# The opening of an attention stage: order of loads, exponential table, zero products on TensorE, and the first pair's order of work

## The diff under test

The first key block is loaded before anything is waited for, the first query blocks after the first of two zeroings, then the weights, then the second pair's. ScalarE does one exponential of a single zero first. TensorE does 44 products of a zero tile into a bank of `psO` that nothing reads before it is overwritten. VectorE copies the weights' high part and makes the first group's reciprocals before the third group's maxima. In the first pair, TensorE makes the next pair's first scores before its own first two units of transposes.

```diff
+WARM = 44
...
+        warm = sb("warm", [1, 2], F32)
...
+        still = sb("still", [P, P], BF16, a)
...
+        warm_zero = sem("warm_zero")
...
+            load_k(0, 0)
+            sp.wait_ge(bd_zero, 1)
+            load_q(0, 0)
+            load_weights(0)
+            load_k(1, 1)
             sp.wait_ge(bd_zero, 2)
-            for t in range(2):
-                load_k(t, t)
-                load_q(t, t)
-            load_weights(0)
+            load_q(1, 1)
...
+            pool.memset(still[:], 0.0).then_inc(warm_zero, 1)
+            pool.memset(warm[:], 0.0).then_inc(warm_zero, 1)
...
+            act.wait_ge(warm_zero, 2)
+            act.activation(warm[:, 1:2], warm[:, 0:1], ACT.Exp)
             act.wait_ge(consts, NCONST)
             for g in range(NG):
                 exps(0, 0, g)
...
-            for g in range(NG):
+            for g in range(2):
                 for b in GROUPS[g]:
                     maximum(0, 0, g, b)
-            for g in range(NG):
+            split_weights(0)
+            reciprocals(0, 0, 0)
+            for b in GROUPS[2]:
+                maximum(0, 0, 2, b)
+            for g in range(1, NG):
                 reciprocals(0, 0, g)
-            split_weights(0)
...
             def pair(n, t):
+                if isinstance(n, int) and n == 0:
+
+                    scores_ready(n + 1, 1 - t)
+                    scores(n + 1, 1 - t, 0)
                 transposes(n, t, 0)
                 transposes(n, t, 1)
-                scores_ready(n + 1, 1 - t)
-                scores(n + 1, 1 - t, 0)
+                if not (isinstance(n, int) and n == 0):
+                    scores_ready(n + 1, 1 - t)
+                    scores(n + 1, 1 - t, 0)
                 transposes(n, t, 2)
                 transposes(n, t, 3)
...
+            pe.wait_ge(warm_zero, 1)
+            for _ in range(WARM):
+                pe.matmul(psO[:, 1, 0:P], still[:], still[:], start=True, stop=True)
             scores_ready(0, 0)
             for g in range(NG):
                 scores(0, 0, g)
```

## The computation

```python
# q, k, v: (4, 8, 576, 64) float32
block = 64
scores = scale * np.matmul(q, k.transpose(0, 1, 3, 2))
mask = (pos[:, None] // block) >= (pos[None, :] // block)
scores = np.where(mask, scores, -1000000000.0)
scores = scores - np.max(scores, axis=-1, keepdims=True)
attn = np.exp(scores)
attn = attn / (np.sum(attn, axis=-1, keepdims=True) + 1e-09)
attn_out = np.matmul(attn, v)
# x = attn_out as 2304 tokens of 512
h = np.maximum(np.maximum(x @ w1, x @ w2), x @ w3)   # 768 wide
x = h @ w_out
# routed: if x @ w_skip > 0, expert = argmax(x @ w_gate) of 8, out = x + gate * (relu(x @ w1[e]) @ w2[e])
```

## The kernel as it stood

| what | value |
|---|---|
| time, median of 3 runs | 640.29 us (639.25 to 640.82) |
| the profiled execution's own time | 638.95 us |
| its span | 636.9 us |
| mean granted TensorE clock | 0.976 |
| TensorE (PE) busy | 580.7 us, 91% of the span |
| VectorE (DVE) busy | 399.1 us, 63% |
| ScalarE (ACT) busy | 241.3 us, 38% |
| GpSimd (POOL) busy | 258.6 us, 41% |

### Its profile

The page is one execution under the profiler, slowest core; times in us unless marked ns, Lnnn a source line. Parts: engine busy times, 40 slices in busy tenths (PEclk is TensorE's granted clock), DMA queues, the critical chain, the costliest instruction groups (busy, mean ns, idle before and its releaser), DMA issues.

```text
span 636.9 us, 11609 instructions
## 1 busy us (share of the span) xinstructions
PE 580.7 (91%) x3350; PEld 492.5 (77%) x3350; DVE 399.1 (63%) x1093; ACT 241.3 (38%) x593; POOL 258.6 (41%) x301
## 2 busy tenths in 40 slices
PE   3799999999997999999999999999999826999994
PEld 1566767667677898998999999999899714777773
DVE  3666666576674212587388388387488466489992
ACT  1657657566573112112112112112121224377661
POOL 2675665756653210122032022122032225177885
PEclk9999999999998999999999999999999967999997
DMA  5134243342420401000100100200205203988710
GB/s 154 44 107 137 80 132 110 101 139 80 128 75 1 160 0 67 35 0 35 66 1 35 66 0 0 99 0 0 100 0 224 108 34 131 343 316 331 287 45 17
DMA packets 42456, 60.33 MB, mean 95 GB/s; under 512 B 25709, under 2 KB 29933, under 8 KB 39232
## 3 DMA queue, kind: packets, MB, share of 16 engines
q1 hardware_dynamic: 40576, 57.60, 26.6%
q0 software_dynamic: 1856, 2.44, 1.3%
HBM read 50.36 MB, written 11.44 MB: 97 GB/s over the span
## 4 chain that ended last, share of the span: by engine, by line
PE 81%; issue 5%; DVE 5%; ACT 5%; DMA 3%; DVEq 1%; SPq 0%; POOL 0%; POOLq 0%; ACTq 0%
PE psS L1252 35%; PE psS L1115 9%; PE psT L1292 8%; PE psO L1145 7%; PE psT L1333 6%; PE psS L1333 6%; PE psT L1167 5%; PE psS L1292 4%; ACT prob L661 2%; DVE nmax L836 2%; ACT PT L677 1%; PE psS L1328 1%; PE psT L1322 1%; DMA qbd<-qT 1%; DMA token_list<-meta,row_idx 1%
## 5 line engine op out<-in xcount | busy, mean ns | idle before, releaser
L1252 PE MATMUL psS<-xsH,WH 128*128 128x384 f32 x432 | 146.5, 339 | 4.6 <-DVE xsL L887 3.2
L1252 PE MATMUL psS<-xsH,WL 128*128 128x384 f32 x432 | 145.2, 336 | 0.0
L1252 PE MATMUL psS<-xsL,WH 128*128 128x384 f32 x432 | 145.2, 336 | 0.0
L575 POOL TENSOR_TENSOR hL<-hmax,hH 128x384 fp32r<-128x384 f32 x36 | 43.8, 1217 | 207.6 <-ACT hH L724 207.6
L896 DVE SCALAR_TENSOR_TENSOR dot_junk<-xo,w9b 128x512 bf16<-128x512 f32 x135 | 104.9, 833 | 0.0
L1115 PE MATMUL psS<-kd,qbd 128*128 128x512 f32 (+7 forms) x320 | 92.6, 422 | 11.2 <-DMA qbd<-qT 8.8
L525 POOL TENSOR_SCALAR prob<-prob,rinv 128x576 f32<-128x576 f32 (+2 forms) x144 | 78.5, 563 | 47.7 <-DVE rinv L831 47.7
L836 DVE TENSOR_REDUCE nmax<-psS 128x1 f32<-128x576 f32 (+2 forms) x144 | 64.2, 485 | 48.2 <-PE psS L1115 46.5
L661 ACT ACTIVATE prob<-psS,nmax 128x576 f32<-128x576 f32 (+2 forms) x144 | 74.4, 533 | 44.1 <-DVE nmax L836 44.1
L1252 PEld LDWEIGHTS psS<-xsH,WH 128*128 128x128 f32 x432 | 81.6, 189 | 5.6 <-POOL WL L530 3.4
L1115 PEld LDWEIGHTS psS<-kd,qbd 128*128 128x128 f32 x320 | 54.3, 194 | 35.7 <-issue 25.4
(11 more groups left out here) (153 smaller groups left out, 844.4 us busy)
## 6 DMA issues: line engine op xcount, KB each, us to landing
raw<-wexp SPq DMA_DIRECT2D x24, 1024.0 KB, 6.1
wst<-wpack SPq DMA_DIRECT2D x16, 384.0 KB, 4.2
kraw<-kT SPq DMA_DIRECT2D x16, 288.0 KB, 3.4
qbd<-qT SPq DMA_DIRECT2D x32, 144.0 KB, 3.6
out<-xo SPq DMA_DIRECT2D x18, 256.0 KB, 2.0
x_rows<-xo SPq DMA_DIRECT2D x18, 256.0 KB, 2.2
vd<-v_main SPq DMA_DIRECT2D x16, 256.0 KB, 3.0
w9b<-w SPq DMA_DIRECT2D x1, 2304.0 KB, 8.9
```

The costliest lines, as they stand in the source:

```text
L1252: last = pe.matmul(psS[:, m, 0:TB], w_up(wb, m, kc, j), xb[:, kc, :], start=(kc == 0 and r == 0), stop=(kc == DC - 1 and r == 2))
```

## Timing with the edit

New time over old: 0.9863, so faster.

| | median | runs |
|---|---|---|
| before, beside it | 639.77 us | 638.88 to 640.82, 4 |
| changed | 630.47 us | 630.3 to 632.82, 4 |
| ratio | 0.9863 | 95% interval 0.9834 to 0.9891 |

In the runs further down two stand far outside the others, one of the kernel before (685.57 us) and one with both old orders of work (1529.23 us), and the ratios leave them out. The profiled execution of the changed kernel took 630.37 us with a span of 628.4 us, 8.5 us less than the 636.9 us of before.

A forecast was written before the change was run, and what follows sets the result against it. The attention stage's serial start was taken as the bound, its gain kept behind a busy TensorE. Loads 1.7, zero products 2.0, table 1.28 and order 2.3 us, with GpSimd perhaps capping, were summed to 6.8 us: 633.5 us, between 631.5 and 636.5.

The forecast's parts named there:

- fixed shift: Behind the first pair: TensorE is busy nearly all of each 11.5 us period, so everything behind keeps the earlier start.
- Loads issued earlier: Start of attention: first key and query loads issued about 1.6 us earlier, first score from 8.77 to about 7.1, 1.7 us gained.
- Zero products: First six score records: 44 zero products from about 1 us on let TensorE start at the fast pace, 2.0 us gained.
- Exponential table: Between the maxima and the first exponential: the 1.28 us table load leaves the chain.
- Order of work: First pair: next pair's scores fill TensorE's wait for normalising, transposes end near 16.4 us, 2.3 us more gained.
- GpSimd's cap: First pair's normalising and weight part: GpSimd finishes 6.4 to 6.7 us earlier against TensorE's 7.2, and may cap the gain.
- The way to the other side: Another low-clock stretch, with late second-pair loads holding up moved scores, eats the gain: about 642 us; over 0.3% slower 0.02.

## Review

### Why the prediction was wrong by a little, and where it was right

The main cause of the measured outcome is the first pair's serial chain (loads, scores, exponentials, normalising, transposes), shorter by about 7 us and kept to the end. In the profiled executions the first pair's values start at 22.00 instead of 29.45 us, and the shift is still 7.44 us at the last but one pair's values (182.74 against 190.18). The medians differ by 9.3 us, 639.77 and 630.47. Six more runs of the same changed kernel had a median of 633.33 us against 640.37 of the kernel before, which is 7.0 us. What lies between 7.0 and 9.3 is chance of the executions, and as far as the two traces of the changed kernel show it, mostly of TensorE's clock (2.5 of the 2.7 us by which they differ).

**The step that failed.** The forecast of 6.8 us took everything behind the first pair as a fixed shift: what is reached earlier is kept, no more and no less, and the clock's low stretches were weighed only as a way to lose time. The profile it rested on held a price that isn't fixed. Ahead of the dense layer TensorE stands still for 3.2 us; in the profile before, the granted clock read 0.50 from 197 to 200 us and the first twelve dense products took 3.69 us. In the changed kernel's first trace it stayed at 1.00 and they took 2.34. With 48 idle products put into that pause they took 2.34 us in both kernels, so it is the clock and not data or weights. A second trace of the same changed kernel had 0.50 and 3.87 us, so it is a draw: chance decides it in each execution. The Trainium skill, TensorE: Matmul & The Clock Gate, section on what is actually happening, says that the activity monitor's window is free-running and isn't reset when a kernel starts; by that rule the same pause may or may not cost the clock. The traces agree: six of seven with the pause unfilled lost 1.3 to 2.7 us, one nothing.

The pieces of the miss are these. In the two profiled executions the span shrank by 8.5 us: 7.45 up to the first values instead of 6.8, then 1.35 at the dense layer's start, less 0.3 behind it. The medians' 9.3 us are 0.8 us more, as the kernel before was profiled in an execution that was quicker than its median (638.95 against 639.77 us). The draw at the dense layer's start is the largest single piece, but not all of it. The range had 2 us below its middle; with 1.35 us open at this pause and the loads' term 0.4 us or more too small, it should have reached lower.

The first four runs were lucky: 630.3, 630.37 and 630.57, then 632.82 us, while of the six later ones one was at 630.33 and the others at 633.15 to 634.57. The mean granted clock of each run goes with it: 0.978 in the four runs below 631 us, 0.973 to 0.975 in the five above 633 (the one at 632.82 us, at 0.978, doesn't fit). The spans of the changed kernel's two traces differ by 2.7 us. Of this 0.24 us is the later first score, 1.56 the dense layer's start and 0.9 the part behind it, where the second trace has one more stretch at the lower clock, from 534.8 to 538.2 us.

**Loads issued earlier: right, under-sized.** Forecast 1.7 us. Three traces with the old loads start the first score at 8.20 to 8.86 us, six with the new at 6.15 to 6.83; the means are 8.61 and 6.51, so 2.1 us. Of this 1.65 us is the earlier issue, near the forecast's 1.6. In the profiled pair of executions it was 2.51 us (8.77 and 6.26). The query's landing also became faster, 3.27 us instead of 4.12 from the start of its wait, with the second pair's loads no longer right behind it; but with equal loads it varied from 3.17 to 3.84 us.

**Zero products: right.** Forecast 2.0 us; the first six score records went from 3.94 to 2.09 us. With the zero products taken away they took 3.68 us and the first values came 1.61 us later relative to the first score. The pace shows that it is the clock: 128-column weight loads took 332 ns without them and 190 ns with them, and 336 ns in a later stretch where the granted clock column reads 0.50. The column reads 1.00 at the start in both kernels, but only because the traces hold no record of the clock there: the first record is at 12.5 us in the kernel before, at 9.4 without zero products and at 3.8 in the changed kernel. The Trainium skill, TensorE: Matmul & The Clock Gate, section on what is actually happening, gives 1.2 GHz as the default state of an idle array. The weight loads agree (332 is 1.75 times 190).

The margin is thin, which the forecast did not see. Of five traces with early loads and zero products the clock rose at 3.8 us in one and only at 5.2 to 5.7 us in four, with 40 to 44 of the 44 products begun. With the old loads put back all 44 ran at the slow pace, the clock rose only at 13.5 us, and the first six score records took 3.98 us. So this gain too depends on the execution; no profiled execution of the kernel with early loads missed it, and whether any of the unprofiled runs did isn't known.

**Exponential table: right.** Forecast 1.28 us; between the maxima's start and the first exponential the chain went from 2.66 to 1.39 us. This is read from the two traces; it was not run alone. The Trainium skill, ScalarE: Activation LUTs, section What ACT_TABLE_LOAD costs, gives about 1283 ns for the load; the trace has 1.28 us.

**Order of work: right in size, wrong in its carrier.** Forecast 2.3 us, less up to 0.7 us for GpSimd, told as the moved scores that fill a wait. In the two profiles the stretch from the first exponential to the first values fell from 14.06 us (15.39 to 29.45) to 12.24 (9.76 to 22.00), 1.8 us. All of it is VectorE's: with TensorE's old order alone put back, the stretch from first score to first values stayed at 15.75 us. VectorE's two moves, the reciprocals and the weights' copy, were not run apart. The reciprocals ahead of the third group's maxima let GpSimd begin at 11.84 us, and then there is no wait left for the moved scores to fill. With both old orders put back the stretch took 19.11 us, 3.37 more: the order's 1.7, and 1.7 of a clock that fell in the 1.99 us pause ahead of the transposes. In the kernel before, which has the same pause, this second loss is again a draw: it is absent in the first trace and there in the one with 48 products put in further down (transposes 1.50 us, scores 3.21). The new order removes this pause, and none of the six traces with VectorE's new order has that loss.

**GpSimd's cap: not seen.** It was feared to hold the gain at 6.8 us. It began the first pair's weight part 7.2 us earlier (17.39 instead of 24.57), about as far ahead as TensorE.

**The way to the other side** (one more low stretch in the last third, that would eat the gain) came in part. From the last values to the end five traces take 429.6 to 430.3 us, among them the kernel before and the changed one's first. Four take 431.1 to 431.6 us, among them the changed one's second, and these four have one more stretch at the lower clock between 534 and 543 us. By the means of the two groups it costs 1.3 us and not the whole gain. As the changed kernel has traces with it and without it, it is a draw too. The kernel before was traced only twice, both times without it, so whether the change makes it more frequent stays open.

The terms as measured, 2.1 + 1.6 + 1.3 + 1.8 = 6.8 us, are near the 7.0 us between the later medians. In the one pair of profiled executions they are 2.51, 1.85, 1.27 and 1.82, which is the 7.45 us. What stays open: why the kernel with both the new start and the filled pause still had one run at 634.28 us, and how often each draw falls out which way, with one trace of most kernels.

### What to carry to other kernels

Read an opening as one chain and price each link; what leaves a serial opening is kept in full if the loop behind it is bound by one engine. Before trusting a shift, look for every pause of the main engine in which the granted clock may fall, and treat its price as a range, since one profile shows one draw; here 48 idle products in the pause took the price away in both traces that had them. Products meant to raise the clock at the start may end before it has risen, as in the one trace here in which they gained nothing: look in the trace for the moment at which it rises, in more than one execution, and do not trust a column that reads full clock ahead of the first record. When two reorderings are made together, the one that feeds the slowest step (here the reciprocals) may make the other worthless, so run each alone.

### What the runs showed of the hardware

At the start of the program TensorE works at its slow pace: weight loads of 332 instead of 190 ns, six score records of 3.68 instead of 2.09 us. The granted clock column reads 1.00 there, because the trace has no record of the clock until it rises; the first record lies at 9.4 to 14.0 us in the four traces where the clock was not up at the first score. Where the column later reads 0.50, the same weight loads take 336 ns. With 44 zero products from 1.03 us on the clock rose at 3.8 us in one trace and at 5.2 to 5.7 us in four; in a sixth, with the old loads, it had not risen when they ended at 5.9 us. A pause of TensorE of 1.99 us was enough in two of three traces for the clock to fall, and one of 3.2 us left it at 1.00 in one of seven. The slow stretch after the 3.2 us pause cost 1.3 to 2.7 us, on kernels that differ only far ahead of it. One more low stretch between 534 and 543 us, in four traces of nine, cost 1.3 us by the means of the two groups.
